# Attention plus two expert layers: bucket rows in the scores, inverses applied per pair of heads, one bank for hashes and values, and transposed probabilities in groups of three blocks

**Profile.** The page is one execution under the profiler, slowest core; times in us unless marked ns, Lnnn a source line. Parts: engine busy times, 40 slices in busy tenths (PEclk is TensorE's granted clock), DMA queues, the critical chain, the costliest instruction groups (busy, mean ns, idle before and its releaser), DMA issues.

```text
span 863.6 us, 11101 instructions
## 1 busy us (share of the span) xinstructions
PE 788.7 (91%) x3744; PEld 663.9 (77%) x3744; DVE 357.1 (41%) x576; ACT 445.2 (52%) x811; POOL 501.4 (58%) x653
## 2 busy tenths in 40 slices
PE   3897978788798967999999999999999999999998
PEld 2786868787687856788888888888888888888886
DVE  3686757576675731322422242223222222232222
ACT  2677657676766843444544454445444444444443
POOL 3888888888888853544444444444444444444442
PEclk9999889898988979999999999999999999999999
DMA  4544445353455303333333333333333433343311
GB/s 120 153 108 104 117 120 145 94 125 96 104 140 145 98 11 104 97 98 98 98 96 91 96 89 95 96 98 98 99 98 98 135 98 95 91 135 106 98 61 49
DMA packets 44856, 88.42 MB, mean 102 GB/s; under 512 B 6528, under 2 KB 8576, under 8 KB 44800
## 3 DMA queue, kind: packets, MB, share of 16 engines
q1 hardware_dynamic: 44800, 87.72, 36.4%
HBM read 59.77 MB, written 3.15 MB: 73 GB/s over the span
## 4 chain that ended last, share of the span: by engine, by line
PE 64%; POOL 14%; issue 9%; DMA 5%; DVE 4%; SPq 2%; ACT 1%; POOLq 0%; ACTq 0%; DVEq 0%
PE ring L694 31%; PE ring L718 8%; PE trans L718 8%; PE ring L716 7%; PE trans L716 7%; DMA even<-odd 5%; POOL lo L304 3%; POOL denom L318 2%; POOL even L336 2%; POOL huge L309 2%; POOL x_lo L341 1%; POOL flat L311 1%; DVE pt_lo L545 1%; POOL raw L296 1%; PE out_acc L677 1%
## 5 line engine op out<-in xcount | busy, mean ns | idle before, releaser
L351 POOL TENSOR_TENSOR wo_lo<-w_raw,wo_hi 128x512 fp32r<-128x512 f32 x96 | 124.9, 1301 | 274.0 <-ACT wo_hi L450 274.0
L694 PE MATMUL ring<-x_hi,wi_hi 128*128 128x512 f32 x384 | 154.0, 401 | 11.1 <-POOL wi_lo L346 7.2
L694 PE MATMUL ring<-x_lo,wi_hi 128*128 128x512 f32 x384 | 152.1, 396 | 0.0
L694 PE MATMUL ring<-x_hi,wi_lo 128*128 128x512 f32 x384 | 151.3, 394 | 0.0
L457 ACT ACTIVATE act_raw<-ring 128x512 f32<-128x512 f32 x96 | 57.7, 601 | 148.3 <-PE ring L694 148.3
L346 POOL TENSOR_TENSOR wi_lo<-w_raw,wi_hi 128x512 fp32r<-128x512 f32 x96 | 124.7, 1299 | 6.8 <-ACT wi_hi L444 6.8
L416 ACT ACTIVATE pt_hi<-trans 128x512 fp32r<-128x512 f32 x144 | 81.7, 597 | 84.7 <-PE trans L663 84.6
L583 DVE SCALAR_TENSOR_TENSOR act_raw<-act_raw,s_col 128x512 f32<-128x512 f32 x48 | 39.4, 821 | 154.1 <-ACT act_raw L457 154.1
L663 PE MATMUL trans<-ident,probs 128*128 128x128 f32 x576 | 86.1, 282 | 15.4 <-POOL probs L324 8.6
L545 DVE TENSOR_TENSOR pt_lo<-trans,pt_hi 128x512 fp32r<-128x512 f32 x144 | 94.0, 680 | 14.8 <-ACT pt_hi L416 14.3
L586 DVE SCALAR_TENSOR_TENSOR act_raw<-act_raw,ring 128x512 f32<-128x512 f32 x48 | 32.9, 686 | 160.9 <-ACT act_raw L457 160.9
(11 more groups left out here) (82 smaller groups left out, 1426.0 us busy)
## 6 DMA issues: line engine op xcount, KB each, us to landing
w_raw<-in_w_in SPq DMA_DIRECT2D x96, 256.0 KB, 2.8
w_raw<-in_w_out SPq DMA_DIRECT2D x96, 256.0 KB, 2.6
raw<-in_qk SPq DMA_DIRECT2D x16, 384.0 KB, 4.9
x_qk<-hi SPq DMA_DIRECT2D x32, 192.0 KB, 3.1
y_qk<-hi SPq DMA_DIRECT2D x32, 192.0 KB, 3.4
y_qk<-lo SPq DMA_DIRECT2D x32, 192.0 KB, 3.7
v_raw<-in_v SPq DMA_DIRECT2D x16, 192.0 KB, 2.9
out<-probs SPq DMA_DIRECT2D x12, 256.0 KB, 2.4
```

The lines of the kernel that those rows point to most:

```text
L351: g.tensor_tensor(wo_lo[u % 2][:], w_raw[:, (2 * u + 1) % RW], words(wo_hi[u % 2][:]), ALU.subtract).then_inc(wo_lo_done, 1)
L694: m = mm(hid[u % 2], a[u % 2][:, w], c[:, x], start=n == 0, stop=n == 3 * KT - 1)
```

**Timings so far.**

| what | before |
|---|---|
| median of 3 runs | 863.84 us |
| the profiled execution | 865.37 us |
| its span | 863.6 us |
| TensorE matmul busy | 788.7 us (91%) |
| VectorE busy | 357.1 us (41%) |
| ScalarE busy | 445.2 us (52%) |
| GpSimd busy | 501.4 us (58%) |
| mean granted TensorE clock | 0.968 |

**Task.**

```python
q_bits = (einsum('bhsd,dk->bhsk', q, proj) > 0)          # 6 bits; the same for k
q_bucket = sum(q_bits * powers, axis=-1)
mask = q_bucket[:, :, :, None] == k_bucket[:, :, None, :]
scores = where(mask, scale * q @ k.T, -1e9)
scores -= max(scores, axis=-1)
attn = exp(scores)
attn = attn / (sum(attn, axis=-1) + 1e-9)
x = (attn @ v)                                           # to 1536 x 512
h = x @ moe_w_in;   x = (s * relu(h)**2 + b) @ moe_w_out
h = x @ moe2_w_in;  out = (h * clip(h + 3, 0, 6) / 6) @ moe2_w_out
```

**Patch.** The hash products now go to a single PSUM bank, one half of the columns at a time. ScalarE turns them into signs, a further product with a pattern of all 64 buckets goes to the same bank, and VectorE marks the matching bucket, so each query and key carries 64 bucket rows in place of 12 bit rows, prepared a head earlier. The products with the values use that same bank, half a head after the other, and VectorE reads it out in place of ScalarE. GpSimd no longer scales the probabilities: the inverses of a head are written to DRAM, broadcast back over partitions, and multiplied once into the output of a pair of heads. The transposes have three banks and run in groups of three blocks, two groups to a unit; TensorE and ScalarE take them up two units after the scores, VectorE three. The heads are taken batch by batch, and the weight buffers go from eight to six. At the start VectorE builds the bucket pattern from small operations. The expert layers' own code is the same.

```diff
+UNLIKE = 2.0 ** 60
 TINY = 1.1754944e-38
-KROW = 32
-ZR = KROW + 2 * BITS
-XR = HD + 2 * BITS
-LAG = 3
-NP = 5
-RW = 8
-GROUPS = QT * QT // 4
+ZR = 2 * BITS
+LAG = 2
+VLAG = 5
+NP = 4
+NT = 3
+RW = 6
+GB = 3
+GROUPS = QT * QT // GB
+HALF = SEQ // 2
...
+def last_group(u):
+    h, t = divmod(u, QT)
+    return h * GROUPS + (QT * t + QT - 1) // GB
...
+            def place_buckets(h):
+                x, placed = x_qk[h % 2], buckets_placed[h % 2]
+                sp.wait_ge(buckets_done, 2 * h + 2)
+                sp.dma_start(words(x[HD:P, 0]), words(buckets[0:HD])).then_inc(placed, 16)
+                sp.dma_start(words(x[HD:P, 1]), words(buckets[HD:P])).then_inc(placed, 16)
+            def spread_inverses(h):
+                sp.wait_ge(inv_done, h + 1)
+                sp.dma_start(inv_dram[h].rearrange("(p t) -> p t", t=QT), inv[:, h * QT:(h + 1) * QT]
+                             ).then_inc(inv_stored, 16)
+                sp.wait_ge(inv_stored, h * 16 + 16)
+                if h >= 2:
+                    sp.wait_ge(norm_done, h // 2)
+                sp.dma_start(inv_rows[own(h)], inv_dram[h].partition_broadcast(HD)).then_inc(inv_placed, 16)
...
             sp.dma_start(b_col[:], b.partition_broadcast(P)).then_inc(sb_loaded, 16)
+            load_raw(2)
             for h in range(NH):
-                if h + 1 < NH:
-                    place(h + 1)
-                if h + 2 < NH:
-                    load_raw(h + 2)
                 if h >= 2:
                     bring_together(h - 2)
                 if h + 1 < NH:
-                    place_bits(h + 1)
-                if h + 2 < NH:
-                    load_v(h + 2)
-                if h >= NH - 4:
+                    place(h + 1)
+                    place_buckets(h + 1)
+                if h >= 1:
+                    spread_inverses(h - 1)
+                if h + 3 < NH:
+                    load_raw(h + 3)
+                if h + 1 < NH:
+                    load_v(h + 1)
+                if h >= NH - 4 and 2 * (h - NH + 4) < RW:
                     for q in range(2):
                         load_weights((h - NH + 4) * 2 + q)
             bring_together(NH - 2)
+            spread_inverses(NH - 1)
             bring_together(NH - 1)
...
-            def flags(u):
-                at = slice(u, u + 1)
-                pool.wait_ge(max_done, u + 1)
-                g.tensor_scalar(huge[:, at], neg_max[:, at], MASKED, 1e30, ALU.is_ge, ALU.mult
-                                ).then_inc(flags_done, 1)
-                g.tensor_scalar(flat[:, at], neg_max[:, at], MASKED, 1.0 / SEQ, ALU.is_ge, ALU.mult
-                                ).then_inc(flags_done, 1)
-            def denominator(u):
-                at = slice(u, u + 1)
-                pool.wait_ge(exp_done, u + 1)
-                pool.wait_ge(flags_done, 2 * u + 2)
-                g.tensor_scalar(denom[:, at], den[:, at], 1e-9, huge[:, at], ALU.add, ALU.add
-                                ).then_inc(denom_done, 1)
-            def normalise(u):
-                at = slice(u, u + 1)
-                pool.wait_ge(inv_done, u + 1)
-                g.tensor_scalar(probs[u % NP], probs[u % NP], inv[:, at], flat[:, at], ALU.mult, ALU.add
-                                ).then_inc(norm_done, 1)
...
+            def normalise(pair):
+                pool.wait_ge(sum_done, pair + 1)
+                pool.wait_ge(inv_placed, pair * 32 + 32)
+                both = even[pair % 2][:].rearrange("r (t p) -> r t p", t=QT)
+                g.tensor_tensor(both, both, inv_rows[:].rearrange("r (p t) -> r t p", t=QT), ALU.mult
+                                ).then_inc(norm_done, 1)
...
+            split_low(1)
+            scale_queries(2)
+            for i in range(NU):
                 h, t = divmod(i, QT)
-                if i < NU:
-                    flags(i)
-                if i >= 1:
-                    normalise(i - 1)
-                if i < NU:
-                    denominator(i)
-                    if t == 0 and h + 1 < NH:
-                        split_low(h + 1)
-                    if t == 2:
-                        values_low(h)
-                    if t == 3 and h % 2 and h >= 3:
-                        add_rest((h - 3) // 2)
-                    if t == 4 and h + 2 < NH:
-                        scale_queries(h + 2)
-                    if t == 5 and h % 2 and h >= 3:
-                        x_low((h - 3) // 2)
-                    if i == NU - 2:
-                        wi_low(0)
-            wo_low(0)
+                if t == 0 and h and h + 2 < NH:
+                    scale_queries(h + 2)
+                if t == 1 and h % 2 == 0 and h >= 4:
+                    x_low((h - 4) // 2)
+                if t == 3 and h + 2 < NH:
+                    split_low(h + 2)
+                if t == 3 and h % 2 and h >= 3:
+                    add_rest((h - 3) // 2)
+                if t == 4 and h % 2 and h >= 3:
+                    normalise((h - 3) // 2)
+                if t == 4:
+                    values_low(h)
+                if i == NU - 5:
+                    wi_low(0)
+                if i == NU - 3:
+                    wo_low(0)
             wi_low(1)
+            x_low(NH // 2 - 2)
             wo_low(1)
-            add_rest(NH // 2 - 1)
             wi_low(2)
             wo_low(2)
+            add_rest(NH // 2 - 1)
+            normalise(NH // 2 - 1)
             wi_low(3)
+            wo_low(3)
             x_low(NH // 2 - 1)
-            wo_low(3)
...
+            def hash_signs(h, c):
+                act.wait_ge(z_ready, 2 * h + c + 1)
+                if h:
+                    act.wait_ge(match_ready, 2 * (h - 1) + c + 1)
+                sc.activation(signs[:, c * HALF:(c + 1) * HALF], out_acc[0:ZR], ACT.Sign, bias=minus_tiny[0:ZR]
+                              ).then_inc(signs_done, 1)
 
             def exponential(u):
                 at = slice(u, u + 1)
                 act.wait_ge(max_done, u + 1)
                 if u >= NP:
-                    act.wait_ge(trans_ready, groups_of(u - NP)[-1] + 1 + (1 if (u - NP) % 2 == 0 else 0))
-                sc.activation(halves(probs[u % NP]), ring[PLACE["scores", u] % 2][:, :, 0:HALF], ACT.Exp,
-                              bias=neg_max[:, at], accum_out=den[:, at]).then_inc(exp_done, 1)
+                    act.wait_ge(trans_ready, last_group(u - NP) + 1)
+                sc.activation(halves(probs[u % NP]), scores_at(u), ACT.Exp, bias=neg_max[:, at], accum_out=den[:, at]
+                              ).then_inc(exp_done, 1)
 
             def turned_high(n):
                 act.wait_ge(trans_ready, n + 1)
                 h, g = divmod(n, GROUPS)
                 if h:
-                    act.wait_ge(pv_ready, 2 * (h - 1) + (1 if 4 * g + 3 < 18 else 2))
-                sc.activation(pt_hi[:, 4 * g:4 * g + 4], trans[n % 2][:].rearrange("p (a n) -> p a n", a=4), ACT.Copy
-                              ).then_inc(pt_hi_done, 1)
+                    act.wait_ge(pv_ready, 2 * (h - 1) + (1 if GB * g + GB - 1 < 18 else 2))
+                sc.activation(pt_hi[:, blocks(n)], turned_at(n), ACT.Copy).then_inc(pt_hi_done, 1)
...
-            for i in range(NU + LAG):
+            hash_signs(0, 0)
+            hash_signs(0, 1)
+            split_high(1)
+            for i in range(NU + LAG + 1):
                 h, t = divmod(i, QT)
-                if i >= LAG:
+                if i in (2, 3):
+                    hash_signs(1, i - 2)
+                if t == 5 and h + 2 < NH:
+                    hash_signs(h + 2, 0)
+                if t == 0 and h and h + 1 < NH:
+                    hash_signs(h + 1, 1)
+                if i < NU:
+                    exponential(i)
+                if LAG <= i < NU + LAG:
                     for n in groups_of(i - LAG):
                         turned_high(n)
-                if i < NU:
-                    exponential(i)
-                if t == 0 and h + 1 < NH:
-                    split_high(h + 1)
-                if t == 1 and h < NH:
+                if t == (2 if h else 4) and h + 2 < NH:
+                    split_high(h + 2)
+                if t == 3 and h < NH:
                     values_high(h)
-                if t == 1 and 2 <= h:
-                    read_out(2 * (h - 2) + 1)
-                if t == 4 and 1 <= h < NH:
-                    read_out(2 * (h - 1))
-                if t == 4 and h % 2 and 3 <= h < NH:
-                    x_high((h - 3) // 2)
-                if i == NU - 3:
+                if t == 0 and h % 2 == 0 and 4 <= h:
+                    x_high((h - 4) // 2)
+                if i == NU - 6:
                     wi_high(0)
-                if i == NU - 1:
+                if i == NU - 4:
                     wo_high(0)
...
+            def match_buckets(h, c):
+                dve.wait_ge(match_ready, 2 * h + c + 1)
                 if h:
-                    dve.wait_ge(bits_placed[(h - 1) % 2], ((h - 1) // 2 + 1) * 32)
```

(224 more changed lines are left out.)

128 lines of the change are left out of this document (47 added, 81 removed).

**Effect.** Slower: a run takes 9.7% more time than it did.

The changed kernel took 947.15 us, the median of 4 runs (945.86 to 955.11), against 864.54 us for the kernel before beside it: 1.097 times as long, 95% interval 1.091 to 1.104. The span of its profiled execution is 945.1 us.

What follows compares the result with a forecast made beforehand. The prediction took a serial loop of waits between TensorE and VectorE as the bound: attention 358 us, 60 more than 298, and 4 for the start gave 928 us; 7 for the clock made 935 us, range 905 to 975.

Steps and rivals of the forecast that it cites:

- serial loop: Attention units: scores, row maximum, low part, transposes and value products follow each other in each iteration; 22.4 us a head.
- GpSimd's 0.99 us scaling of each unit: Attention of the kernel before: GpSimd sets the pace, busy 67.04 of 80 us; the change takes this limit away.
- 60 us more in the attention: All 16 heads: 358 us in the changed kernel against 298 us for the 96 units before.
- 4 us for a longer start: Kernel start: bucket pattern and hash in two halves through one bank add an estimated 4 us.
- 7 us for a lower granted clock: Attention: TensorE idles over 1 us per unit, so a lower clock may stretch its parts of the loop, 7 us.
- The pace before: Attention of the kernel before: 180/58 = 3.1 us a unit, about 298 us for all 96.
- 22.4 forecast: One head of the changed kernel's attention: 22.4 us at nearly full clock, 358 us for all heads.
- my 3.9: Each of the four iterations of a head that have value products: 3.9 us.
- The two without were put at 3.4: The other two iterations of a head, with hash and match steps instead of value products: about 3.4 us each.
- The other side: Attention: VectorE reaches the low part early, TensorE's work sets near 17.5 us per head; about 850 us; chance of faster 0.08.

Runs made afterwards that it cites:

- kernel of 834.9 us: Changed kernel with both low parts before the maximum, both reads before the exponential, inverses spread late and value products between the two transposed groups: 834.9 us, ratio 0.964.

**Why the prediction was right.**

I forecast a slower kernel, 935 us in a range of 905 to 975, against 864 before. It took 947.15 us, 1.097 times as long (1.091 to 1.104).

**The main cause is a serial loop made by the order of VectorE's list.** In iteration i TensorE transposes two groups of three blocks of probabilities, which ScalarE reads out as the high part and VectorE as the low part. With three banks the second group needs the bank of the first group of the iteration before, and VectorE's low part that empties this bank stands behind row maximum i, which needs scores i. The value products and scores i+1 stand behind the transpose. So scores, maximum (0.96 us), low part (0.48), transposes (0.55) and value products (1.05) follow each other, 3.80 us per iteration, and TensorE waited 92.4 us for the low part, in 90 waits. Three things were shown by changing only an order or the number of banks:

- with the value products moved into the wait, and the same instructions otherwise, the kernel took 882.3 us, 65 us less (67 were worked out from the loop before the run);
- with both low parts ahead of the maximum it took 906.6 us, and with one of them ahead 870.7 us;
- with two banks in place of three, so that both groups wait, it took 1015.9 us.

The Trainium skill (PSUM — Partial Sum Buffer, section "Engine vs sequencer instructions") says that the queues of ScalarE, VectorE and GpSimd are strictly first in, first out, and that matmuls keep program order. This case agrees: low parts that were due waited behind a maximum that had no bearing on them, 547 ns of work held back for over a microsecond (ScalarE's read that this low part needed began at 174.50 us and takes 0.48, and the low part started at 176.10). The Trainium skill also says (Perfetto Trace Analysis, "Optimization Strategy") that a gap that repeats can mean too little PSUM for the next tile. Here it was so only in part: two banks made it worse, but with the same three banks two changes of order (low parts before the maximum, ScalarE's reads before the exponential) cut the repeated wait from 95.3 to 18.6 us.

**GpSimd was a limit before, and the relief is real but small.** The prediction said that GpSimd's 0.99 us scaling of each unit set the pace. With the scaling alone left out, the kernel before took 845.1 us, 22 us less. That the pace of GpSimd was all of it isn't shown: TensorE was as busy in that stage (240 of 285 us, GpSimd 238), and in the heads that gained most, 3 us each, the granted clock rose from 0.81 or 0.82 to 1.00. In the changed kernel GpSimd's busy time fell by 149 us and none of it reached the end, since the loop took its place.

**The sizes.** The sum was 60 us more in the attention (298 to 358), 4 us for a longer start and 7 us for a lower granted clock, 71 in all. Between the spans it was 81.5 us: 79.3 between the first and the last row maximum (285.5 to 364.8), 5.7 in the start, and 3.5 less behind the last maximum. The loop itself was sized well, and two terms made the growth come out too small:

- The pace before. I divided a stretch of 180 us by the 58 units counted in it and had 3.1 us; over the whole stage it was 3.01. For 96 units that is 9 us of missing growth.
- The lower clock, 7 us. The loop was added up from times at nearly full clock, so its slow stretches had to come on top. At a granted clock of 1.00 a head took 22.45 us in the changed kernel, in nine of the 16 heads. Five others had an iteration or two at a lower one, 0.50 in a whole iteration of 5.62 us, and took 10.7 us more together. The mean over the attention was 0.93 in both kernels; the pace before, being measured, had its own slow stretches in it already. Only where the waits grew further, with two banks, did the mean fall, to 0.86.

The 22.45 us of a head at full clock stand against 22.4 forecast, and here there was luck. The four iterations with value products took 3.8 us against my 3.9. The two without were put at 3.4; in the chain the one with the hash products took 3.3, but the one that hands the bank from signs to buckets took 3.91 us (186.05 to 189.96 us), since VectorE's bucket step (0.67 us) is in the loop too. The errors cancelled.

**The other side.** I gave 850 us as the time if the loop didn't bind, because VectorE got to the low part early. With the loop removed on both VectorE and ScalarE the kernel took 862.2 us, and 846.7 us once the inverses no longer blocked SyncE's queue. So the estimate was fair for the kernel with all of this done, but there were two more limits behind the first: a loop through the exponential, and that queue. The round trip of the inverses through DRAM cost nothing in the changed kernel (947.5 us without the transfers), and their place in the queue cost 15 us when the loops were gone.

**What wasn't the cause.** The single bank for hashes, buckets and values was the natural suspect, but TensorE waited only 3.0 us on its signs in the attention of the changed kernel, and the bank was used in the same way in a kernel of 834.9 us. Its part of the loop was small: 0.1 us in one iteration of a head, from the bucket step. Where the loop was cut the same wait grew, to 23.6 us with both low parts ahead of the maximum and 9.2 us in the kernel of 834.9 us. The 64 bucket rows and the groups of three are in that kernel as well. How much each of these alone costs or brings wasn't measured.

**What to carry to other kernels.**

When an engine is relieved, look for the next limit in the order of the other engines' lists: write down for iteration i which earlier iteration each wait reaches, and if a cycle leads from scores i to scores i+1 through several engines, its length is a floor on the pace, whatever the busy shares are. Take work that is already due (low parts, reads of finished banks) before work that waits for the newest result, and fill a wait that can't be removed with work that doesn't depend on it. After each removed limit look again: here three reorderings (the low parts, ScalarE's reads, the value products) and a later transfer turned 947 us into 835. The reads ahead of the exponential made the changed kernel slower by themselves, and leaving the transfers out of it changed nothing; both paid once the low parts had been moved.

**What the runs showed that I had not expected.**

- Moving the low parts ahead of the maximum made a second loop, through the exponential (3.40 us an iteration against 3.80), so that reordering VectorE alone gave only 40 us; reordering ScalarE alone made the kernel 11 us slower (958.3 us); both together gave 85 us (862.2 us).
- The loop through the exponential is shorter with one low part in it than with both: 870.7 us with one low part ahead of the maximum, 906.6 us with two. Making half of an engine's due work first can be better than making all of it.
- Filling TensorE's waits with value products gave 12 us even where only 9.0 us of waits for the low part were left, of which 7.3 went; where the rest came from was not settled.
- An iteration of the loop at a granted clock of 0.50 took 5.62 us in place of 3.81, since 18 matmuls of it took 4.72 us in place of 2.61. Such stretches account for 10.7 us of the growth in the changed kernel. With two banks they stood at the start of 14 heads in place of five, and of the 0.71 us more a unit the longer loop explains 0.47.
